# Attention of a three-part network: q and k transposed on the host, fp32 projection on 64-row tiles, 768-column vector operations, an unrolled pipeline of units, weight loads inside the attention

## The diff under test

The host lays out q and k transposed, with two heads of 64 dimensions on the 128 rows for 1152 tokens, and a second pair of heads below (64 rows each). It lays out v token by token with its column of ones and zeros, and w_phi twice. On the chip the input transposes and the hi and lo copies are gone; the projection is one fp32 matmul for each tile of 128 tokens on 64 rows, two such row tiles side by side, into two-bank PSUM tiles. The maximum and the subtraction work on 768 columns at a time (6 groups a unit in place of 10). kv has 128 rows of tokens in place of 64, with one double-wide tile where two heads meet; its sums go to one bank. k, q, v and kv_sb have two buffers each, the units are unrolled in Python on every engine, k is projected ahead of q, and the order of work is set anew. 22 weight loads of the first expert layer are issued in six portions during units 0 to 5; 6 of the 28 base slots overlap the attention's buffers, where 10 did. The last tokens of each batch are divided straight into x_sb, without the copy through xl.

In the diff, long runs of removed lines are cut, as they stand in the kernel above.

```diff
 U = 2 * B
...
+UT = 2 * S // P
+UN = 2 * S
+GT = 3
+NG = UT // GT
+NI = 5
 VW = DH + 1
-KVW = 2 * VW
-NW = 66
-QW = 64
+PVW = 2 * VW
+VCOLS = (UT + 1) * VW
+STRADDLE = UT // 2
...
-LATE_EARLY = 3
+LATE = 6
+LATE_EARLY = 2
 XT_SLOTS = 9
 CHUNKS = 4 * E
...
-    qp = at("qp", [P, 2, UJ * P], XT0)
-    kp = at("kp", [P, UJ, 2, P], XT0 + 2 * UJ * P * 4)
+    qp = at("qp", [P, 2, 2 * UN], XT0)
+    kp = at("kp", [P, 2, UT, 2, P], XT0 + 4 * UN * 4)
...
+    (dq, v0, v1, kv0, kv1, mx, den), C2A = run(C1, [
+        ("dq", [P, 2, UT, P], FP32), ("v0", [P, 2, VCOLS], FP32), ("v1", [P, 2, VCOLS], FP32),
+        ("kv0", [P, 2, 2, PVW], FP32), ("kv1", [P, 2, 2, PVW], FP32), ("mx", [P, 2, 2, GT], FP32), ("den", [P, 2, 4], FP32)])
+    (wphi, qT0, qT1, kT0, kT1), C2 = run(C2A, [
+        ("wphi", [P, NF], FP32), ("qT0", [P, UN], FP32), ("qT1", [P, UN], FP32), ("kT0", [P, UN], FP32), ("kT1", [P, UN], FP32)])
+    vb, kv_sb, qT, kT = [v0, v1], [kv0, kv1], [qT0, qT1], [kT0, kT1]
     (c_tok, p_tok, p_cur, w2raw, ct), C3 = run(C1, [
...
         @block.sync
         def _(sp):
             def load_q(u):
-                sp.dma_start(qst[:, :, :], q_u[u]).then_inc(q_loaded, 16)
+                sp.dma_start(qT[u % 2][:, :], q[u]).then_inc(q_loaded[u % 2], 16)
             def load_k(u):
-                sp.dma_start(kst[:, :, :].rearrange("p (a j) d -> p a (j d)", a=2), k_u[u]).then_inc(k_loaded, 16)
+                sp.dma_start(kT[u % 2][:, :], k[u]).then_inc(k_loaded[u % 2], 16)
             def load_v(u):
...
+                sp.dma_start(vb[u % 2][:, :, :], v[u]).then_inc(v_loaded[u % 2], 16)
+            load_k(0)
+            sp.dma_start(wphi[:, :], w_phi).then_inc(wphi_loaded, 16)
             load_q(0)
...
             load_v(0)
+            load_k(1)
+            load_q(1)
+            load_v(1)
             sp.dma_start(phi_sb[:, :, :], moe_phi.rearrange("(kt p) s -> p kt s", p=P)).then_inc(routing_loaded, 16)
             sp.dma_start(wg_sb[:, :, :], moe2_w_gate.rearrange("(kt p) e -> p kt e", p=P)).then_inc(routing_loaded, 16)
...
+            for u in range(U - 2):
+                sp.wait_ge(pj_ready, 2 * NG * u + NG)
+                load_k(u + 2)
+                sp.wait_ge(pj_ready, 2 * NG * (u + 1))
                 load_q(u + 2)
...
+                sp.wait_ge(kv_ready, 2 * (u + 1))
+                load_v(u + 2)
+                for n in range(EARLY * u // (U - 2), EARLY * (u + 1) // (U - 2)):
+                    load_chunk(sp, n)
             sp.wait_ge(pj_ready, 2 * NG * U)
             for n in range(EARLY, BASE_SLOTS - LATE_EARLY):
                 load_chunk(sp, n)
...
+            sp.wait_ge(divided, NI * U)
             for n in range(BASE_SLOTS - LATE_EARLY, BEFORE_LATE):
                 if n == BASE_SLOTS + 2:
...
+            def kv_out(u, r):
+                act.wait_ge(kv_ready, 2 * u + r + 1)
+                A(kv_sb[u % 2][:, r, :, :], ps[4][:, :2 * PVW].rearrange("p (c d) -> p c d", c=2), ACT.Copy).then_inc(kv_stored, 1)
+            def q_features(u, g, r):
+                act.wait_ge(dt_ready, 2 * NG * u + 2 * g + r + 1)
+                cols = slice(UN * r + GT * P * g, UN * r + GT * P * (g + 1))
+                A(qp[:, 0, cols], ps[5][:, :GT * P], ACT.Exp)
+                A(qp[:, 1, cols], ps[5][:, :GT * P], ACT.Exp, scale=-1.0).then_inc(q_feat, 1)
             def k_features(u, g):
...
+                act.wait_ge(shifted, 2 * NG * u + g + 1)
+                x = kp[:, :, GT * g:GT * (g + 1), 0, :]
+                A(kp[:, :, GT * g:GT * (g + 1), 1, :], x, ACT.Exp, scale=-1.0)
+                A(x, x, ACT.Exp).then_inc(k_feat, 1)
+            for u in range(U + 1):
+                if u > 0:
+                    q_features(u - 1, 1, 0)
                     kv_out(u - 1, 1)
...
+                    q_features(u - 1, 1, 1)
+                    for r in range(2):
+                        q_features(u - 1, 2, r)
+                if u < U:
+                    for g in range(NG):
+                        k_features(u, g)
+                    kv_out(u, 0)
+                    for r in range(2):
+                        q_features(u, 0, r)
             for T in range(0, NT, 2):
...
             def shift(u, which, g):
-                t0, n = GROUPS[g]
                 use = 2 * NG * u + NG * which + g
                 dve.wait_ge(pj_ready, use + 1)
-                src = ps[2 + (NG * which + g) % 2][:, :P * n].rearrange("p (t f) -> p t f", t=n)
-                m = mx[:, which, t0:t0 + n]
+                src = pj[use % 2][:, :, :GT * P].rearrange("p r (t f) -> p r t f", t=GT)
+                m = mx[:, use % 2, :, :]
                 V.tensor_reduce(out=m, in_=src, axis=AX.X, op=ALU.max, apply_absolute_value=True).then_inc(max_found, 1)
                 dve.wait_ge(max_found, use + 1)
...
+                if which == 0 and g == 0 and u > 0:
+                    dve.wait_ge(kv_ready, 2 * u)
+                dst = dq[:, :, GT * g:GT * (g + 1), :] if which else kp[:, :, GT * g:GT * (g + 1), 0, :]
+                V.tensor_tensor(dst, src, m.unsqueeze(3).broadcast_to([P, 2, GT, P]), ALU.subtract).then_inc(shifted, 1)
+            def divide(u, i):
+                b, half = u // 2, u % 2
+                n = NI * u + i
+                rows = slice(0, P) if i < BT else slice(64 * (b % 2), 64 * (b % 2) + 64)
                 dve.wait_ge(num_ready, n + 1)
-                src = ps[6 + i % 2][0:m, :4 * NW].rearrange("p (h c) -> p h c", h=4)
-                dd = den[0:m, i % 2, :]
+                src = ps[6 + n % 2][rows, :4 * VW].rearrange("p (h c) -> p h c", h=4)
+                dd = den[rows, n % 2, :]
                 V.tensor_scalar(dd.unsqueeze(2), src[:, :, DH:VW], 1e-6, None, ALU.add).then_inc(den_added, 1)
                 dve.wait_ge(den_added, n + 1)
                 V.reciprocal(dd, dd).then_inc(den_inverted, 1)
                 dve.wait_ge(den_inverted, n + 1)
-                cols = slice(256 * half, 256 * half + 256)
-                dst = x_sb[:, BT * b + i, cols] if i < BT else xl[:, b, cols]
+                dst = x_sb[rows, BT * b + i if i < BT else BT * B + b // 2, 256 * half:256 * half + 256]
                 V.tensor_tensor(dst.rearrange("p (h d) -> p h d", h=4), src[:, :, 0:DH],
...
+                                dd.unsqueeze(2).broadcast_to([rows.stop - rows.start, 4, DH]), ALU.mult).then_inc(divided, 1)
+            for u in range(U + 1):
+                if u < U:
+                    shift(u, 0, 0)
+                    shift(u, 0, 1)
+                if u > 0:
+                    divide(u - 1, 0)
+                if u < U:
+                    shift(u, 0, 2)
+                if u > 0:
+                    divide(u - 1, 1)
+                    divide(u - 1, 2)
+                if u < U:
                     shift(u, 1, 0)
...
+                if u > 0:
+                    divide(u - 1, 3)
+                    divide(u - 1, 4)
+                if u < U:
+                    shift(u, 1, 1)
+                    shift(u, 1, 2)
...
-            def t_q(u, g):
+            def project(u, which, g):
+                use = 2 * NG * u + NG * which + g
                 if g == 0:
...
+                    pe.wait_ge((k_loaded, q_loaded)[which][u % 2], 16 * (u // 2 + 1))
+                if use >= 2:
                     pe.wait_ge(shifted, use - 1)
...
+                src = (kT, qT)[which][u % 2]
+                for j in range(GT):
+                    for r in range(2):
+                        rows, t = slice(64 * r, 64 * r + 64), GT * g + j
+                        ins = M(pj[use % 2][:, r, P * j:P * (j + 1)], src[rows, P * t:P * (t + 1)], wphi[rows, :], start=True, stop=True)
                 ins.then_inc(pj_ready, 1)
...
+            def t_shifted(u, g, r):
+                m = 2 * NG * u + 2 * g + r
+                if r == 0:
+                    pe.wait_ge(shifted, 2 * NG * u + NG + g + 1)
+                if m > 0:
+                    pe.wait_ge(q_feat, m)
+                for j in range(GT):
+                    ins = TR(ps[5][:, P * j:P * (j + 1)], dq[:, r, GT * g + j, :], ident[:, :])
                 ins.then_inc(dt_ready, 1)
-            def numer(u, i, bank_used):
-                m = P if i < BT else LEFT
+            def kv(u, r, c):
+                if c == 0:
+                    if r == 0:
+                        pe.wait_ge(k_feat, NG * (u + 1))
+                        pe.wait_ge(v_loaded[u % 2], 16 * (u // 2 + 1))
+                    if u > 0 or r > 0:
+                        pe.wait_ge(kv_stored, 2 * u + r)
+                for n, t in enumerate([STRADDLE] + [t for t in range(UT) if t != STRADDLE]):
+                    first = VW * (t + (t > STRADDLE))
+                    width = PVW if t == STRADDLE else VW
+                    o = PVW * c + (VW if t > STRADDLE else 0)
+                    for w in range(0, NF, 64):
+                        ins = M(ps[4][w:w + 64, o:o + width], kp[:, r, t, c, w:w + 64], vb[u % 2][:, r, first:first + width],
```

(230 more changed lines are left out.)

87 lines of the change are left out of this document (removed).

## The computation

```python
def phi(x):                                   # x: 4 x 8 heads x 576 tokens x 64
    proj = x @ w_phi                          # w_phi: 64 x 128, float32
    proj = proj - max(abs(proj), axis=-1, keepdims=True)
    return concatenate([exp(proj), exp(-proj)], axis=-1)
q_p, k_p = phi(q), phi(k)
kv = einsum('bhsf,bhsd->bhfd', k_p, v)
z = k_p.sum(axis=2)
attn = einsum('bhsf,bhfd->bhsd', q_p, kv) / (einsum('bhsf,bhf->bhs', q_p, z)[..., None] + 1e-06)
x = attn.transpose(0, 2, 1, 3).reshape(2304, 512)
# then a soft mixture of 8 experts (w1: 512 x 1024, w2: 1024 x 512 each), 32 slots:
#   logits = x @ phi; dispatch softmax over tokens, combine softmax over slots
# then 8 dense experts, weighted by a matrix P that 8 rounds of row and column sums normalise:
#   out += P[:, e] * (relu(x @ w1[e]) @ w2[e])
```

## The kernel as it stood

| | before |
|---|---|
| time, median of 3 runs | 1190.03 us (1187.57 to 1193.86) |
| time of the profiled execution | 1191.19 us |
| its span | 1189.3 us |
| TensorE (PE) busy | 1146.5 us, 96% |
| TensorE weight loads (PEld) busy | 940.0 us, 79% |
| VectorE (DVE) busy | 516.4 us, 43% |
| ScalarE (ACT) busy | 338.5 us, 28% |
| HBM read, written | 81.41 MB, 4.72 MB |
| instructions | 21675 |

### One profiled run, no edit

The page is one execution under the profiler, slowest core; times in us unless marked ns, Lnnn a source line. Parts: engine busy times, 40 slices in busy tenths (PEclk is TensorE's granted clock), DMA queues, the critical chain, the costliest instruction groups (busy, mean ns, idle before and its releaser), DMA issues.

```text
span 1189.3 us, 21675 instructions
## 1 busy us (share of the span) xinstructions
PE 1146.5 (96%) x8825; PEld 940.0 (79%) x8825; DVE 516.4 (43%) x1044; ACT 338.5 (28%) x734; POOL 11.2 (1%) x25
## 2 busy tenths in 40 slices
PE   6989899899999999999999999999999999999998
PEld 6878788745666888888888888888888888888887
DVE  6767677331544443433433343344334333433332
ACT  4545455311311223332222222122222222221110
POOL 2000000000100000000000000000000000000000
PEclk9989899899999999999999999999999999999999
DMA  6222235899577310100110010001001000100111
GB/s 125 63 63 62 63 87 213 323 343 390 203 232 210 89 37 27 41 5 1 38 34 1 10 45 19 2 27 45 1 1 45 27 1 19 36 1 18 45 45 53
DMA packets 76353, 91.77 MB, mean 77 GB/s; under 512 B 42464, under 2 KB 42592, under 8 KB 76256
## 3 DMA queue, kind: packets, MB, share of 16 engines
q1 hardware_dynamic: 76256, 90.34, 24.5%
HBM read 81.41 MB, written 4.72 MB: 72 GB/s over the span
## 4 chain that ended last, share of the span: by engine, by line
PE 87%; DVE 5%; issue 3%; ACT 2%; DMA 2%; SPq 0%; ACTq 0%; DVEq 0%
PE ps L1153 22%; PE ps L1152 22%; PE ps L1151 22%; PE ps L1137 6%; PE ps L885 4%; DVE mx L600 2%; DVE kp L603 1%; PE ps L897 1%; PE ps L1099 1%; PE ps L1033 1%; DMA wslot<-in_moe_w_dram 1%; PE ps L844 1%; PE ps L868 1%; PE ps L1055 1%; ACT kp L439 1%
## 5 line engine op out<-in xcount | busy, mean ns | idle before, releaser
L1153 PE MATMUL ps<-w2hl,hsp 128*128 128x512 f32 x1152 | 452.8, 393 | 0.0
L1152 PE MATMUL ps<-w2hl,hsp 128*128 128x512 f32 x1152 | 451.2, 392 | 0.0
L1151 PE MATMUL ps<-w2hl,hsp 128*128 128x512 f32 x1152 | 449.4, 390 | 0.0
L765 DVE SCALAR_TENSOR_TENSOR hsp<-ps,hsp 128x384 fp32r<-128x384 f32 x384 | 192.1, 552 | 524.9 <-ACT hsp L529 524.8
L529 ACT ACTIVATE hsp<-ps 128x384 fp32r<-128x384 f32 x384 | 163.1, 491 | 651.2 <-PE ps L1137 651.2
L1153 PEld LDWEIGHTS ps<-w2hl,hsp 128*128 128x128 f32 x1152 | 216.5, 188 | 46.0
L1152 PEld LDWEIGHTS ps<-w2hl,hsp 128*128 128x128 f32 x1152 | 216.6, 188 | 42.5
L1151 PEld LDWEIGHTS ps<-w2hl,hsp 128*128 128x128 f32 x1152 | 216.8, 188 | 42.0 <-issue 0.2
L773 DVE SCALAR_TENSOR_TENSOR acc<-ps,p_cur,acc 128x512 f32<-128x512 f32 x126 | 93.6, 743 | 12.8 <-PE ps L1153 12.8
L1137 PE MATMUL ps<-ct,a_cur 128*128 128x384 f32 x288 | 68.2, 338 | 0.0
L1137 PEld LDWEIGHTS ps<-ct,a_cur 128*128 128x128 f32 x288 | 53.2, 187 | 9.4
(11 more groups left out here) (165 smaller groups left out, 743.6 us busy)
## 6 DMA issues: line engine op xcount, KB each, us to landing
wslot<-in_moe_w_dram SPq DMA_DIRECT2D x68, 512.0 KB, 10.1
w1late<-in_moe_w_dram SPq DMA_DIRECT2D x56, 256.0 KB, 5.5
w2raw<-in_moe_w_dram SPq DMA_DIRECT2D x56, 256.0 KB, 2.6
qst<-in_q_dram SPq DMA_DIRECT2D x8, 576.0 KB, 4.6
kst<-in_k_dram SPq DMA_DIRECT2D x8, 576.0 KB, 4.6
vbd<-in_v_dram SPq DMA_DIRECT2D x32, 144.0 KB, 3.7
out_dram<-acc SPq DMA_DIRECT2D x16, 256.0 KB, 2.0
a_all<-ast SPq DMA_DIRECT2D x28, 128.0 KB, 2.3
```

Of the source, the lines that this page charges most:

```text
L765: V.scalar_tensor_tensor(out=hsp[par][:, 1, ft, :], in0=hidden_bank(n, ft)[:, :CH], scalar=0.0, in1=hsp[par][:, 0, ft, :].bitcast(FP32), o ...
L1151: M(ps[4 + tt][:, :], hi, w[:, 0, ft, :], start=(ft == 0), stop=False)
L1152: M(ps[4 + tt][:, :], hi, w[:, 1, ft, :], start=False, stop=False)
L1153: ins = M(ps[4 + tt][:, :], lo, w[:, 0, ft, :], start=False, stop=(ft == FT - 1))
```

## Forecast, written ahead of the run

The prediction took the chain between TensorE and VectorE to bound the attention stage. Its sum was 1190 - 46 (units) - 2 (opening) - 5 (weight wait) = 1137 us; it predicted 1138 us, range 1121 to 1162.

## Measured

The kernel now needs 3.6% less time.

The changed kernel takes 1147.66 us (median of 4 runs, 1145.57 to 1150.34) against 1190.09 us for the kernel before (4 runs beside it): ratio 0.9642, 95% interval 0.9625 to 0.9658, 42.4 us less. That is inside the forecast range and 9.7 us above the forecast figure.

A forecast was written before the change was run, and what follows sets the result against it.

The forecast's parts named there:

- The new unit: Attention stage: one unit after the change takes 20.5 to 21 us, from 18.3 us on TensorE and some 2 us of waiting.
- 70 ns a record: Projection in each attention unit: 72 matmul records at 70 ns, scaled from the old kv's 17.5 ns, make 5 us.
- the 2.3 us put down for 18 of them: Transposes in each attention unit of the changed kernel: 2.3 us of TensorE's 18.3 us.
- the step of 6.5 us less a unit: Attention stage: units fall from 27.4 us to 20.5 to 21 us, 6.5 us less; over seven overlapped units 46 us.
- a gap of 2.33 us at the back edge: Attention loop of the kernel before: one gap of 2.33 us at the back edge, within two units of 54.8 us.
- four rounding passes a unit: Attention stage: work removed includes four rounding passes per unit, beside 18 transposes, the fp32r split and the loop.
- The opening: Start of the attention stage: a shorter opening gives about 2 us more.
- The early weight loads: First expert layer's 12.60 us weight wait: 22 chunks arrive during attention, 25 still stream, so only 5 us is saved.
- The strongest way to a slower kernel: Attention stage: short waits lower TensorE's clock, 18.3 us become about 36, total about 1255 us; chance of slower 0.04.

## Looking back

### Why the forecast was right, and which of its steps were not

The time fell in the range, and the direction was right. The main cause of the measured gain is work taken out of the attention stage and its loop. On the kernel before, writing the loops out alone gave 10.6 us, and transposing q and k on the host with one fp32 projection (no input transposes, no rounding and remainder passes) gave 21.6 us more. About 9.4 us came with the rest of the rewrite together (64-row tiles, 768 columns, k ahead of q, the new order and its waits, kv on 128 rows). The traces place the steps (profiled executions, us):

| kernel | first kv batch | the seven units | last stretch | attention ends |
|---|---|---|---|---|
| before | 27.42 | 180.0 | 20.9 | 228.35 |
| its loops written out | 25.61 | 167.5 | 20.4 | 213.49 |
| and q and k transposed on the host | 21.44 | 152.0 | 20.2 | 193.61 |
| changed kernel | 14.26 | 148.3 | 19.9 | 182.47 |

**The new unit was forecast well.** It was put at 20.5 to 21 us, out of 18.3 us of TensorE work and some 2 us of waits behind the one bank of the q features; it takes 20.99 us, with TensorE busy for 18.87 us and idle for 2.1. Over the whole kernel 12.4 us of TensorE's idle time ahead of the transposes of q ended on an exponential of the q features, 1.55 us a unit. The projection was sized at 70 ns a record, from the old 64-row kv with twice the columns and half the tiles at once, and takes 72.5 ns; with the projection put on all 128 rows a record takes 112 to 128 ns, a unit 22.79 us and the kernel 1160.73 us. Without its paired tiles the changed kernel is thus no faster than the kernel before with loops written out and host transposes (1157.01 us). The Trainium skill (TensorEngine Tiling (Array Packing), Tiling Modes) states that different tiles can load weights and multiply in parallel; these record times agree, though no run here had 64-row tiles that were not in pairs. The three transposes of a group take 0.48 to 0.55 us, so the 2.3 us put down for 18 of them are about 3.0.

**The old unit was read too long: the step of 6.5 us less a unit failed.** A pair of units, 54.8 us with one back edge in it, was halved to 27.4 and taken seven times. The seven took 180.0 us, 25.7 us each. Just two of them held a back edge, and the last took only 21.3 us. Nothing of a next unit's input transposes stood in it: with the loops written out the last unit was 3.1 us shorter than the others, and with the input transposes gone as well 0.9 us. So the units gave 31.7 us and not 46.

**The loop was a part of the gain that the forecast did not price by itself.** Its text names a gap of 2.33 us at the back edge; the 54.8 us of the pair hold the whole price. In the trace of the kernel before, a unit with an edge is 5.2 us longer than one with the loops written out and the unit behind it 0.8 us, about 6 us for each edge. The gap is 2.3 us of it, and 3.8 us of work at the lower clock about 1.9 us more. By the medians both edges together are worth 10.6 us. The Trainium skill (Runtime: NRT & Kernel Launch, Instruction fetch mechanics) states that a taken branch outside the fetched pages waits for a fetch; the gap at the edge, and its absence with the loops written out, agree. Gaps of 1.0 to 2.6 us without a releaser stand in straight-line parts of these kernels too, and no run here shows what fills them.

**The work that was removed was counted short.** The forecast names four rounding passes a unit; the trace of the kernel before has six on ScalarE and six remainder passes on VectorE (two of each six only 128 columns wide). Their price did not enter the sum, which went by the length of the new unit. With the loops written out, taking them and the input transposes away brought a unit from 24.37 to 21.8 us, and TensorE alone then set it.

**The opening was taken as 2 us and gave 13.2.** The first kv batch begins at 14.26 us in place of 27.42. In the kernel before, the chain waits for k until 9.02 and goes on with transposes and rounding; in the changed one the first projection begins at 6.01. With k ahead of q, three maxima and subtractions of 768 columns stand ahead of the first kv batch, from 6.93 to 12.60. With host transposes, but q first and 512 columns, all ten groups do, from 7.54 to 19.61: 6.4 us of the 7.2 us between these two kernels. The share of k first alone was not run, nor that of the wider operations. Of the 1.8 us that the opening was shorter with the loops written out, 0.9 us was k landing earlier (8.13 against 9.02), which is no work of the loop.

**The early weight loads were counted at 5 us and gave none.** The wait went from 12.6 to 11.6 us, but the time from the attention's end to the end of that wait only from 59.3 to 58.9 us, and the span behind the attention stayed at 961 us. With the 22 loads issued late again the kernel took 1146.06 us, against 1147.66 us. The step that failed is that weights which arrive earlier shorten this wait. In both kernels loads for all 39 slots of the ring had been issued when the first expert layer came to need slots freed, and what the layer waits for are the 25 chunks beyond them: 34.8 us from the layer's begin to the end of the wait before, and 34.4 us after, at 386 GB/s in the wait itself.

The errors partly cancel, and that part of the closeness is luck: 14 us too much in the units and 5 us too much for the weights, against 11 us too little for the opening and 1 us at the end. (The terms of the forecast add up to 1137 us; the figure given was 1138.) The strongest way to a slower kernel, a clock held low by many short waits, did not come: the mean granted clock was 1.00 in each of the seven units. From the first kv batch on it fell only in the last stretch of the stage (0.91 there), behind the last transposes.

### What to carry to other kernels

Take the length of a repeated unit over all of its repeats, edges and last one apart, before multiplying a saving. A load that is issued earlier brings nothing where the buffers are full in time anyway: look for a stretch in which the queue is idle ahead of the wait. When VectorE, ScalarE and TensorE alternate on the chain, taking work from all of them can leave the stage to one: here a unit became TensorE's alone. Once TensorE sets most of the chain, cheaper matmuls pay in part; here 1.8 us of 2.95 us a unit. Price the opening of a pipeline by the operations that stand ahead of its first useful batch, and not as a remainder.

### What the runs showed of the hardware

- A change of tile shape goes with 0.15 to 0.2 us more on TensorE. With the projection on 128 rows, three transposes take 0.33 us behind it and 0.48 us behind the 64-column kv; 12 projection records take 1.34 us behind transposes and 1.53 us behind kv or the numerator. The Trainium skill (TensorEngine Tiling (Array Packing), Tiling Modes) states that a change of tiling mode drains the engine; these numbers agree.
- At a back edge of the kernel before, TensorE was idle for 4.71 us. The granted clock fell from 1.00 to 0.50 in the course of it, ahead of the last 2.3 us, and came back 3.8 us after work resumed. In the changed kernel a standstill of 1.06 us in the midst of matmuls left it at 1.00. Behind its last transposes, where TensorE alternated with ScalarE and then stood for 1.01 us, it was still 1.00, and it fell to 0.50 after work had resumed at 175.85, for 176.5 to 179.5.
- TensorE can stand without a visible releaser in straight-line code: 1.97 us in the kernel before, 1.55 and 2.58 us with its loops written out, 2.52 us with host transposes, 1.06 and 1.01 us in the changed kernel. The cause stays open.
- Splitting a 768-column maximum of 0.95 us into two of 384 gives two records of 0.55 us, but only 0.07 us more of busy time a pair (48.8 - 45.6 us over 48).
